# A fused attention and gated-MLP kernel in pairs of tiles: GpSimd makes all seven later sets of weight sums in pair one, and the order of three engines shifts

## The chip, the cores and the metric

One core of one Trainium2 chip. The metric is the device time of one execution in microseconds. TensorE multiplies into PSUM, VectorE, ScalarE and GpSimd work on elements, SP issues transfers, and all run by themselves, tied by semaphores.

## The reference

Three steps on 6016 tokens of 256 channels, in float32:

```
qn, kn = q, k divided by their norms over the tokens;  a = softmax(kn^T qn / tau)     (256 x 256)
x  = v a                                                                              (6016 x 256)
xn = x / sqrt(mean(x^2) + 1e-6) * g;   y = (silu(xn w_gate) * (xn w_val)) w_out       d_ff 1536
out = (h - tanh(h)) w_out2,  h = y w_in2                                              d_ff 2048
```

## The kernel before, in words

**Precision.** A float32 factor is held as a high part rounded to TensorE's fp32r and a low part, the rest. A product is three matmuls: high by high, low by high, high by low. For each operand ScalarE makes the high part (a cast) and VectorE or GpSimd the low part (a subtraction with two inputs in SBUF).

**Stages.** First q and k are read and the attention matrix is made. Then tile zero (512 tokens) goes through both MLPs with plain weights, while weights are loaded and split. Then come five pairs of tiles, and a last short tile.

**A pair** treats two tiles and two blocks of weights at a time with Winograd's form of Strassen's scheme: seven products P1 to P7 of sums of blocks instead of eight. It needs the weights' sums beside the plain weights. They lie in a DRAM buffer "combined" as 20 groups; two groups are one of ten sets. GpSimd makes a set c from raw weights (add_sums: four instructions of 128x256 in place; split_sums: a cast of 128x1024 for the high part, a subtraction of 128x1024 for the low one), SP stores it, and GpSimd's own queue loads each group into one of three slots of "stream" (load_group), two groups ahead: the load for group i+2 waits for P4 of group i-1. The order on GpSimd's queue is that of the program: a load stands behind the set's instructions that come before it.

**Where the sets are made before.** Five (EARLY_SETS) in tile zero, in two slots that lie in "stream"; five in pair one, in two slots in the place of y_ops, adds in an even group and split in the odd one behind it.

**A gated group** (i = 0 to 11 of a pair). TensorE: P1, P5, P2, half a down block of unit k=1 of the group before, P6, P3, the other half, P7, the down block of k=0, P4. P6 adds onto the bank of P1 and so waits for ScalarE's copy of P1 (copy_p1, L1126), P3 likewise for copy_p5 (L1133), P7 for copy_u, the copy of P6 (L1140); P4 waits for c22. VectorE makes c11 = P1 + P2 (L1682), c12 (L1690, from copy_u and P3), c22 (L1701, from copy_p5 and P7), the gate products (L1710) and the low parts h_lo (L1673). ScalarE makes the curves (L1109) and the casts h_hi (L1119). Units k=0 and 1 feed the down product.

**A wide group** (g = 0 to 7) has four units, tanh instead of silu and a difference (L1718) instead of a product. Group g=0 begins with turn: the next pair's x is made (L2037), the gated result y becomes operands (casts L1155, low parts L1745; T4 is the last). In g=1 to 7 the next pair's x is normalised in pieces between the groups' own work: squares (L1031), their sum and transpose, the quad sums (L1355, L1360), the square root on ScalarE (which loads another table and then the first again), scales, differences, casts.

**Order.** All of it is written out by hand, for each engine: gated_group, wide_group, turn, next_x and behind_gated. V_AT and V_LOW_AT name the gated groups in which the next two tiles of v are transposed and split.

Of the kernel before, what the change touches and what calls it, by code (L numbers as in the profile page):

```python
# [36 lines left out]
PARTS = 7  # L37
# [11 lines left out]
Y_DIFFS = (T3, T1, T2, T4)  # L49
V_AT = (5, 8)  # L50
V_LOW_AT = (6, 9)
X_ORDER = (B11, B21, T1, T2, T3, B22, T4)
# [15 lines left out]
def build(nc, q, k, v, tau, w_gate, w_value, w_down, w_up2, w_down2, rms_g, out):  # L68
# [64 lines left out]
    SET_DMAS, RAW_DMAS = 32, 64  # L133
    EARLY_SETS = 5
    set_place = [("gv", c) for c in range(GV)] + [("up2", c) for c in range(UP2)]
# [16 lines left out]
    with ExitStack() as ctx:  # L152
# [181 lines left out]

        raw_loaded = [sem(f"raw_loaded{n}") for n in range(2)]
        combine_step = sem("combine_step")
# [269 lines left out]
        def sums_part(c, h):  # L606

            if c < EARLY_SETS:
                return wg0[:, c % 2, h, :]
            return y_ops[:, h, 2 * (c % 2):2 * (c % 2) + 2, :].rearrange("p j m -> p (j m)")  # L610

        def sums_raw(c):

            if c < EARLY_SETS:
                return stream_in[:, c % 2, BLOCK:]
            return y_in[:, 1, 2 * (c % 2):2 * (c % 2) + 2, :].rearrange("p j m -> p (j m)")

# [17 lines left out]
        def load_raw(eng, c):  # L635

            if c < 2:
                eng.wait_ge(bank_full, before(0, ("value", 2 * c + 1)) + 1)
                eng.wait_ge(plain_stored[c], SET_DMAS)
            elif c < EARLY_SETS or c >= EARLY_SETS + 2:  # L640
                eng.wait_ge(sums_stored[c - 2], SET_DMAS)
            raw = sums_raw(c).rearrange("p (j q n) -> p j q n", j=2, q=4)
            for q in range(4):
                eng.dma_start(raw[:, :, q, :], quarter_of(c, q)).then_inc(raw_loaded[c % 2], 16)

# [4 lines left out]
        def _(sp):  # L650
# [45 lines left out]
            def store_sums(c):  # L696
                sp.wait_ge(combined_ready, c + 1)
                store_set(sp, c, 0, [sums_part(c, h) for h in range(2)], sums_stored[c])
# [38 lines left out]
            load_raw(sp, 2)  # L737
            load_block(11)
            load_block(12)
            store_sums(1)  # L740
            store_plain(6)
            load_raw(sp, 3)
            load_block(13)
            load_block(14)
            store_sums(2)
            store_plain(7)
            load_raw(sp, 4)
            load_block(15)
            store_sums(3)
            load_block(16)  # L750
            store_plain(8)
            store_sums(4)
            store_plain(9)
# [3 lines left out]
            sp.wait_ge(bank_full, BANKS)  # L757
            sp.wait_ge(combined_ready, EARLY_SETS)
            load_raw(sp, EARLY_SETS)
            load_raw(sp, EARLY_SETS + 1)  # L760
            for p in range(1, PAIRS + 1):
                sp.wait_ge(xop_lo, PARTS * p)
                load_v(2 * p + 1, TILE if p < PAIRS else SHORT)
                if p == 1:
                    store_tile(0, 0, out_rows, out_turned, 0)
                    store_sums(EARLY_SETS)
                    load_raw(sp, EARLY_SETS + 2)
                    store_sums(EARLY_SETS + 1)
                    load_raw(sp, EARLY_SETS + 3)
                else:  # L770
                    store_pair(p - 1, 1)
                    store_pair(p - 1, 0)
                if p < PAIRS:
                    sp.wait_ge(v_turned, 2 * p)
                    load_v(2 * p + 2, TILE)
                if p == 1:
                    store_sums(EARLY_SETS + 2)
                    load_raw(sp, EARLY_SETS + 4)
                    store_sums(EARLY_SETS + 3)
                    store_sums(EARLY_SETS + 4)  # L780
            store_pair(PAIRS, 1)
# [9 lines left out]
        def _(pool):  # L791
# [47 lines left out]
            def add_sums(c):  # L839

                raw = sums_raw(c).rearrange("p (j q n) -> p j q n", j=2, q=4)
                pool.wait_ge(raw_loaded[c % 2], RAW_DMAS * (c // 2 + 1))
                for n, (into, a, b, op) in enumerate(((3, 2, 3, ALU.add), (2, 0, 2, ALU.subtract),
                                                      (0, 3, 0, ALU.subtract), (1, 1, 0, ALU.subtract))):
                    if n > 0:
                        pool.wait_ge(combine_step, 4 * c + n)
                    nc.gpsimd.tensor_tensor(raw[:, :, into, :], raw[:, :, a, :], raw[:, :, b, :],
                                            op).then_inc(combine_step, 1)

            def split_sums(c):  # L850
                pool.wait_ge(combine_step, 4 * c + 4)
                nc.gpsimd.tensor_copy(sums_part(c, 0), sums_raw(c)).then_inc(combined_hi, 1)
                pool.wait_ge(combined_hi, c + 1)
                nc.gpsimd.tensor_tensor(sums_part(c, 1), sums_raw(c), f32(sums_part(c, 0)),
                                        ALU.subtract).then_inc(combined_ready, 1)

            def load_group(p, i):

                n = group_base(p) + i
                if n < STREAMED:  # L860
                    if n < 2:
                        pool.wait_ge(sums_stored[EARLY_SETS - 2 + (EARLY_SETS - n) % 2], SET_DMAS)
                    else:
                        pool.wait_ge(bank_full, before(0, ("value", 5)) + 1)
                        pool.wait_ge(plain_stored[2], SET_DMAS)
                elif n < group_base(PAIRS + 1) + STREAMED:
# [20 lines left out]
            def pair(p):  # L887
                for i in range(GROUPS):
                    if p > 1 or i > 0:
                        load_group(*(p, i + 2) if i + 2 < GROUPS else (p + 1, i + 2 - GROUPS))  # L890
                    if p == 1 and i < 2 * (SETS - EARLY_SETS):
                        c = EARLY_SETS + i // 2
                        if i % 2 == 0:
                            add_sums(c)
                        else:
                            split_sums(c)

# [7 lines left out]
        def _(act_e):  # L905
# [255 lines left out]
            def turn(p):  # L1161
# [53 lines left out]
            def gated_group(p, i):  # L1215
                copy_p1(p, i)
                if i > 0:
                    cast_block(p, i - 1, 0)
                elif p > 1:
                    cast_block(p - 1, GROUPS - 1, 2)  # L1220
                copy_p5(p, i)
                if i == 0 and p > 1:
# [3 lines left out]
                if i == V_LOW_AT[1] and p < PAIRS:  # L1226
                    cast_pair_v(2 * p + 2, TILE)
                curve_of(p, i, 0, ACT.Silu)
                copy_u(p, i)
                curve_of(p, i, 1, ACT.Silu)  # L1230
                cast_block(p, i, 1)

            def wide_group(p, i):
# [23 lines left out]
                cast_block(p, i, 3)  # L1257
                if g == 0:
                    if p < PAIRS:
                        act_e.wait_ge(yop_lo, PARTS * p)  # L1260
                        square_x(p, N1)
                    else:
                        last_squares()

# [39 lines left out]
        def _(dve):  # L1304
# [466 lines left out]
            def next_x_first(p, g):  # L1771
                if g == 1:
                    add_pair_squares(p, N1)
                    turn_pair_squares(p, N1)
                if g == 2:
                    add_pair_squares(p, N2)
                    turn_pair_squares(p, N2)
                if g == 4:
                    spread_pair(p)
# [11 lines left out]
            def next_x_second(p, g):  # L1791
                if g == 1:
                    reduce_pair_squares(p, N1)
                if g == 2:
                    reduce_pair_squares(p, N2)
                    pair_quads(p)
# [28 lines left out]
            def gated_group(p, i):  # L1825
# [10 lines left out]
                else:  # L1836
# [4 lines left out]
                    make_c11(p, i)  # L1841
                    low_block(p, i - 1, 0)
                if i == V_AT[0]:
                    turn_v(2 * p + 1, TILE if p < PAIRS else SHORT)
# [4 lines left out]
                if i == V_LOW_AT[1] and p < PAIRS:  # L1849
                    split_pair_v(2 * p + 2, TILE)  # L1850
                make_c12(p, i)
                make_c22(p, i)
# [4 lines left out]
            def wide_group(p, i):  # L1857
# [10 lines left out]
                make_c12(p, i)  # L1868
                less_curve(p, i, 0)
                make_c22(p, i)  # L1870
                less_curve(p, i, 1)
# [49 lines left out]
        def _(pe):  # L1921
# [136 lines left out]
            def pair(p):  # L2058
# [47 lines left out]
                def behind_gated(i):  # L2106
                    part_1(i)
                    part_5(i)
                    part_2(i)
                    if i == 1:  # L2110
                        pe.wait_ge(*(po_turned, outs_base(p) - KC) if p > 1 else (out_turned, KC))
                    down_half_block(p, i - 1, 1, 0)
                    part_6(i)
                    part_3(i)
                    down_half_block(p, i - 1, 1, 1)
                    part_7(i)
# [353 lines left out]
```

## Time and profile before

| | |
|---|---|
| median of 3 runs | 1149.79 us (1149.34 to 1154.0) |
| the profiled execution | 1154.9 us |
| its span | 1153.0 us |
| TensorE matmul, busy | 1117.8 us (97%) |
| VectorE, busy | 888.2 us (77%) |
| ScalarE, busy | 695.2 us (60%) |
| GpSimd, busy | 180.1 us (16%) |

The span runs from the first to the last instruction. Busy is the union of an engine's instructions; matmuls overlap, so a busy TensorE can still be slower than its peak. In the rows, L and a number is the line of the kernel, "w_in" is also the place of the copies and c sums of a group, and "x12" counts instructions merged into one row.

### The profile page before, as it was taken

The numbers are of one execution on the slowest core, as the hardware profiler recorded it, in microseconds if no ns is written. First come the engines' busy times: TensorE is split into PE (matmuls) and PEld (weight loads), VectorE is DVE, ScalarE is ACT, GpSimd is POOL, SyncE is SP. The second block draws the span as 40 slices with busy tenths as digits, with TensorE's granted clock in tenths as the row PEclk, the third lists the DMA queues.
The fourth block names the chain that finished last, engine by engine and source line by source line (L and its number), as shares of the span: only waits on it lengthen the run. The fifth ranks groups of instructions, "written<-read, shape, count | busy, mean of one in ns | idle before, by whom it ended". The sixth has DMA issues, their size and how long they took to land.

```text
span 1153.0 us, 15115 instructions
## 1 busy us (share of the span) xinstructions
PE 1117.8 (97%) x5018; PEld 922.1 (80%) x5018; DVE 888.2 (77%) x1380; ACT 695.2 (60%) x1181; POOL 180.1 (16%) x208
## 2 busy tenths in 40 slices
PE   9999889999999999999999999999999999899998
PEld 8877667777788887788888778888778888678998
DVE  6897987878897667897676888676988666777766
ACT  7845654558675557765566776555877555666222
POOL 4763625520000000000000000000000000000110
PEclk9999999999999999999999999999999999999999
DMA  9759777742236543226543324654232743232652
GB/s 367 263 163 340 267 222 248 225 177 100 84 110 165 165 146 108 90 96 154 163 158 110 110 90 116 178 165 143 77 110 92 178 146 131 89 110 73 145 163 72
DMA packets 142269, 176.10 MB, mean 153 GB/s; under 512 B 92400, under 2 KB 113008, under 8 KB 129392
## 3 DMA queue, kind: packets, MB, share of 16 engines
q0 software_dynamic: 17280, 115.35, 29.8%
q1 hardware_dynamic: 124480, 59.27, 18.2%
q8 instruction: 40, 0.66, 0.2%
q10 hardware_dynamic: 432, 0.52, 0.1%
q14 instruction: 37, 0.30, 0.1%
HBM read 147.98 MB, written 27.13 MB: 152 GB/s over the span
## 4 chain that ended last, share of the span: by engine, by line
PE 84%; DVE 9%; issue 3%; ACT 3%; DMA 1%; SPq 0%; ACTq 0%; DVEq 0%
PE ring L2020 37%; PE out_acc L1997 15%; PE y_acc L1997 15%; PE ring L2172 5%; PE y_acc L1929 2%; DVE h_lo L1673 2%; PE y_acc L2206 2%; PE ring L2037 2%; DVE h_lo L1518 1%; PE y_acc L1939 1%; DVE act L1710 1%; DVE w_in L1701 1%; PE out_acc L2262 1%; PE ring L2188 1%; PE out_acc L2206 1%
## 5 line engine op out<-in xcount | busy, mean ns | idle before, releaser
L2020 PE MATMUL ring<-x_ops,stream 128*128 128x512 f32 x1260 | 317.6, 390 | 1.6 <-DVE w_in L1701 0.8
L2020 PEld LDWEIGHTS ring<-x_ops,stream 128*128 128x128 f32 x1260 | 236.3, 188 | 52.5 <-DVE w_in L1701 2.2
L2020 PE MATMUL ring<-y_ops,stream 128*128 128x512 f32 x840 | 224.2, 395 | 15.5 <-DVE w_in L1701 10.0
L1119 ACT CAST h_hi<-act 128x512 fp32r<-128x512 f32 x280 | 173.7, 620 | 90.9 <-DVE act L1710 88.3
L1109 ACT ACTIVATE act<-w_in 128x512 f32<-128x512 f32 x240 | 151.3, 632 | 124.3 <-DVE w_in L1690 90.0
L1673 DVE TENSOR_TENSOR h_lo<-act,h_hi 128x512 fp32r<-128x512 f32 x280 | 207.6, 741 | 14.0 <-ACT h_hi L1119 13.4
L1997 PE MATMUL out_acc<-h_hi,wd 128*128 128x512 f32 x560 | 205.9, 392 | 4.4 <-DVE h_lo L1673 4.0
L2020 PEld LDWEIGHTS ring<-y_ops,stream 128*128 128x128 f32 x840 | 157.1, 189 | 55.7 <-DVE w_in L1701 14.5
L1997 PE MATMUL y_acc<-h_hi,wd 128*128 128x512 f32 x560 | 201.6, 389 | 0.0
L876 POOL DMA_DIRECT2D stream<-combined x120 | 64.4, 536 | 877.3 <-PE ring L2020 819.6
L1997 PEld LDWEIGHTS out_acc<-h_hi,wd 128*128 128x128 f32 x560 | 105.1, 188 | 31.7 <-DVE h_lo L1673 9.2
L1997 PEld LDWEIGHTS y_acc<-h_hi,wd 128*128 128x128 f32 x560 | 105.2, 188 | 21.9
L1997 PE MATMUL out_acc<-h_lo,wd 128*128 128x512 f32 x280 | 109.2, 390 | 0.0
L1997 PE MATMUL y_acc<-h_lo,wd 128*128 128x512 f32 x280 | 109.0, 389 | 0.0
L1690 DVE TENSOR_TENSOR w_in<-w_in,ring 128x512 f32<-128x512 f32 x100 | 68.2, 682 | 46.5 <-PE ring L2020 43.6
L1126 ACT COPY w_in<-ring 128x512 f32<-128x512 f32 x100 | 58.8, 588 | 74.6 <-PE ring L2020 74.0
L1682 DVE TENSOR_TENSOR w_in<-w_in,ring 128x512 f32<-128x512 f32 x100 | 68.5, 685 | 44.2 <-PE ring L2020 44.2
L1701 DVE TENSOR_TENSOR w_in<-w_in,ring 128x512 f32<-128x512 f32 x100 | 68.5, 685 | 35.9 <-PE ring L2020 34.8
L1718 DVE TENSOR_TENSOR act<-w_in,act 128x512 f32<-128x512 f32 x120 | 82.1, 684 | 11.1 <-ACT act L1109 11.0
L1140 ACT COPY w_in<-ring 128x512 f32<-128x512 f32 x100 | 58.5, 585 | 26.2 <-PE ring L2020 24.7
L997 ACT ACTIVATE act<-ring 128x384 f32<-128x384 f32 (+1 forms) x53 | 28.4, 539 | 68.6 <-PE ring L2172 61.6
L1710 DVE TENSOR_TENSOR act<-ring,act 128x512 f32<-128x512 f32 x60 | 41.5, 691 | 29.2 <-PE ring L2020 29.2
(281 smaller groups left out, 1524.9 us busy)
## 6 DMA issues: line engine op xcount, KB each, us to landing
stream<-combined POOLq DMA_DIRECT2D x100, 1024.0 KB, 5.1
combined<-wg SPq DMA_DIRECT2D x22, 512.0 KB, 6.0
stream<-combined POOLq DMA_DIRECT2D x20, 512.0 KB, 4.0
combined<-y_ops SPq DMA_DIRECT2D x10, 512.0 KB, 3.8
qk_in<-in_k_dram SPq DMA_DIRECT2D x9, 512.0 KB, 9.1
qk_in<-in_q_dram SPq DMA_DIRECT2D x9, 512.0 KB, 10.2
v_in<-in_v_dram SPq DMA_DIRECT2D x72, 64.0 KB, 2.3
combined<-wu SPq DMA_DIRECT2D x8, 512.0 KB, 7.6
```

The lines of the kernel that those rows point to most:

```text
L876: pool.dma_start(stream[:, n % STREAMED, cols], combined[i][:, cols]).then_inc(stream_loaded[n % STREAMED], 16)
L1109: nc.scalar.activation(act[:, curve_slot(i, k), :], src, func).then_inc(curve_ready[k], 1)
L1119: nc.scalar.copy(h_hi[:, unit_slot(i, k), :], block_at(i, k)).then_inc(unit_hi[k], 1)
L1126: nc.scalar.copy(p1_copy, part_bank(i, P1)).then_inc(p1_copied, 1)
L1140: nc.scalar.copy(u_copy, part_bank(i, P6)).then_inc(u_copied, 1)
L1673: nc.vector.tensor_tensor(h_lo[:, slot, :], block_at(i, k), f32(h_hi[:, slot, :]), ALU.subtract).then_inc(unit_lo[k], 1)
L1682: nc.vector.tensor_tensor(c11, p1_copy, part_bank(i, P2), ALU.add).then_inc(c11_ready, 1)
L1690: nc.vector.tensor_tensor(c12, u_copy, part_bank(i, P3), ALU.add).then_inc(c12_ready, 1)
L1701: nc.vector.tensor_tensor(c22, p5_copy, part_bank(i, P7), ALU.add).then_inc(c22_ready, 1)
L1718: nc.vector.tensor_tensor(slot, sum_of(i, k), slot, ALU.subtract).then_inc(unit_made[k], 1)
L1997: ins = nc.tensor.matmul(acc[n][:, d, :], down_weight(kind, f, d, w_part), (h_hi if part else h_lo)[:, slot, :], start=f == 0 and w_part a ...
L2020: ins = nc.tensor.matmul(part_bank(i, part), streamed(group_base(p) + i, s, w_part, at), made[:, 0 if x_part else 1, OPERAND[part], :], st ...
```

## The change

- EARLY_SETS goes from five to three. The three early sets take three slots, so none waits for another's store; each of groups 0 to 2 of pair one waits for its own slot's set.
- Seven sets are made in pair one, one whole set in each of groups 0 to 6, in three slots; the low part in two instructions of 128x512. SP's loads of raw weights and stores of sums follow.
- Gated groups: on TensorE P6 and P3 come ahead of the down block of k=1, which is no longer split. ScalarE does copy_p5 ahead of the cast of k=0, and copy_u ahead of the first curve. On VectorE c12 comes ahead of the work on v. v is turned in groups 7 and 9 (was 5 and 8) and split in 8 and 10 (was 6 and 9).
- Wide half: T4's cast ahead of copy_p5 and copy_u; the squares of the first tile move from the end of group 0 into group 1, of the second from group 1 into 2, and their sums, transposes and reductions one group later; the quad sums move into group 3; c22 comes ahead of the first difference in groups 0 and 3. In pair five the squares stay in group 0.

```
-V_AT = (5, 8)                                   +V_AT = (7, 9)
-V_LOW_AT = (6, 9)                               +V_LOW_AT = (8, 10)
-    EARLY_SETS = 5                              +    EARLY_SETS = 3
 split_sums(c), GpSimd:
-  nc.gpsimd.tensor_tensor(sums_part(c, 1), sums_raw(c), f32(sums_part(c, 0)), ALU.subtract)
+  for r in range(2):
+      half = slice(r * BLOCK // 2, (r + 1) * BLOCK // 2)
+      nc.gpsimd.tensor_tensor(sums_part(c, 1)[:, half], sums_raw(c)[:, half],
+                              f32(sums_part(c, 0)[:, half]), ALU.subtract)
 load_group, n < 3:
-  the waits of two groups on sums_stored[3], [4], of the third on plain_stored[2]
+  pool.wait_ge(sums_stored[n], SET_DMAS)
 pair, GpSimd:
-  if p == 1 and i < 2 * (SETS - EARLY_SETS):    (add_sums in even i, split_sums in odd i)
+  if p == 1 and i < SETS - EARLY_SETS:
+      add_sums(EARLY_SETS + i)
+      split_sums(EARLY_SETS + i)
 turn, ScalarE:
   y_operand(p, T3)
+  y_operand(p, T4)
   copy_p5(p, G)
   copy_u(p, G)
-  y_operand(p, T4)
 next_x, ScalarE:
   if g == 1:
+      act_e.wait_ge(yop_lo, PARTS * p)
+      square_x(p, N1)
+  if g == 2:
       square_x(p, N2)
 gated_group, ScalarE:
   copy_p1(p, i)
+  copy_p5(p, i)
   cast_block(p, i - 1, 0)
-  copy_p5(p, i)
   ...
+  copy_u(p, i)
   curve_of(p, i, 0, ACT.Silu)
-  copy_u(p, i)
 wide_group, ScalarE, end of g == 0:
-  square_x(p, N1) for p < PAIRS
 wide_group, VectorE:
+  if g in (0, 3):
+      make_c22(p, i)
+      less_curve(p, i, 0)
+  else: as before, less_curve(p, i, 0), make_c22(p, i)
 behind_gated, TensorE:
   part_1(i), part_5(i), part_2(i)
-  down_half_block(p, i - 1, 1, 0)
   part_6(i)
   part_3(i)
-  down_half_block(p, i - 1, 1, 1)
+  down_block(p, i - 1, 1)
   part_7(i)
```

## Rows read from the trace of the kernel before

**Rows 1.** The page's chain that ended last: share of the span by engine.

```profile
PE 84%; DVE 9%; issue 3%; ACT 3%; DMA 1%; SPq 0%; ACTq 0%; DVEq 0%
```

**Rows 2.** The chain in order of time, pair two: start us, us, what.

```profile
380.02 2.72 PE ring L2020 x12
```

**Rows 3.** TensorE's waits in 345:526, pair two: us in total, times, longest.

```profile
PE ring L2020 <- DVE w_in L1701: 2.0, 2, 1.1
PE ring L2020 <- ACT w_in L1133: 0.8, 1, 0.8
```

**Rows 4.** The same in 163:252, the gated groups of pair one.

```profile
PE out_acc L1997 <- DVE h_lo L1673: 3.6, 9, 0.7
PE ring L2020 <- DVE w_in L1701: 0.8, 1, 0.8
PE ring L2020 <- ACT w_in L1140: 0.6, 1, 0.6
```

**Rows 5.** The same in 108:163, the end of tile zero.

```profile
PE out_acc L2206 <- DVE h_lo L1518: 5.4, 4, 2.0
```

**Rows 6.** VectorE by line in 112:138: xcount | busy us, mean ns | idle before.

```profile
L1518 DVE TENSOR_TENSOR h_lo<-act,h_hi 128x512 fp32r<-128x512 f32 x7 | 7.5, 1078 | 0.0
...
L1556 DVE TENSOR_TENSOR out_rows<-out_rows 128x512 f32<-128x512 f32 x1 | 1.5, 1521 | 0.0
```

**Rows 7.** VectorE by line in 138:160.

```profile
L1518 DVE TENSOR_TENSOR h_lo<-act,h_hi 128x512 fp32r<-128x512 f32 x9 | 6.1, 677 | 0.0
```

**Rows 8.** GpSimd by line, whole span.

```profile
L847 POOL TENSOR_TENSOR y_in<-y_in 128x256 f32<-128x256 f32 x20 | 19.0, 950 | 17.5 <-DMA y_in<-in_moe_w_val_dram 16.2
...
L854 POOL TENSOR_TENSOR y_ops<-y_in,y_ops 128x1024 fp32r<-128x1024 f32 x5 | 13.7, 2733 | 0.4
...
L852 POOL CAST y_ops<-y_in 128x1024 fp32r<-128x1024 f32 x5 | 5.3, 1051 | 0.0
```

**Rows 9.** GpSimd in order of time: start us, us, what, [idle before].

```profile
133.26 3.23 POOL L854 TENSOR_TENSOR wg<-stream_in,wg 128x1024 fp32r<-128x1024 f32 x1
...
170.22 0.57 POOL L876 DMA_DIRECT2D stream<-combined  x1 [6.83 <-PE ring L2020]
...
171.93 2.74 POOL L854 TENSOR_TENSOR y_ops<-y_in,y_ops 128x1024 fp32r<-128x1024 f32 x1
...
245.02 0.57 POOL L876 DMA_DIRECT2D stream<-combined  x1 [4.43 <-PE ring L2020]
```

**Rows 10.** VectorE in order of time, pair one.

```profile
172.92 2.29 DVE L1673 TENSOR_TENSOR h_lo<-act,h_hi 128x512 fp32r<-128x512 f32 x1
```

**Rows 11.** The loads of line 876 in 160:250, issue to landing.

```profile
DMA to landing us min/median/max: 5.0/5.5/6.9
```

**Rows 12.** Three engines in order of time, gated group 9, pair two.

```profile
417.26 2.88 PE L2020 MATMUL ring<-x_ops,stream 128*128 128x512 f32 x12
...
418.88 0.59 ACT L1126 COPY w_in<-ring 128x512 f32<-128x512 f32 x1 [0.54 <-PE ring L2020]
...
423.68 0.69 DVE L1701 TENSOR_TENSOR w_in<-w_in,ring 128x512 f32<-128x512 f32 x1 [0.38 <-PE ring L2020]
```

**Rows 13.** Three engines in order of time, wide groups 0 and 1, pair two.

```profile
452.39 0.62 ACT L1155 CAST y_ops<-out_rows 128x512 fp32r<-128x512 f32 x1
...
454.85 0.68 DVE L1701 TENSOR_TENSOR w_in<-w_in,ring 128x512 f32<-128x512 f32 x1
...
455.58 1.65 PE L2020 MATMUL ring<-y_ops,stream 128*128 128x512 f32 x6 [1.05 <-DVE w_in L1701]
...
457.90 1.15 ACT L1031 ACTIVATE vt<-xt 128x512 f32<-128x512 f32 x2
...
460.09 0.98 PE L2020 MATMUL ring<-y_ops,stream 128*128 128x512 f32 x3 [0.81 <-ACT w_in L1133]
```

**Rows 14.** Two engines in order of time, wide group 3, pair two.

```profile
480.98 1.28 ACT L1036 ACT_TABLE_LOAD   x1
...
484.67 0.69 DVE L1718 TENSOR_TENSOR act<-w_in,act 128x512 f32<-128x512 f32 x1 [2.20 <-ACT act L1109]
```

More of the change, by code:

```diff
@@ L49 @@
 Y_DIFFS = (T3, T1, T2, T4)
-V_AT = (5, 8)
-V_LOW_AT = (6, 9)
+V_AT = (7, 9)
+V_LOW_AT = (8, 10)
 X_ORDER = (B11, B21, T1, T2, T3, B22, T4)
@@ L333, in build @@
         stored_last = sem("stored_last")
-        raw_loaded = [sem(f"raw_loaded{n}") for n in range(2)]
+        raw_loaded = [sem(f"raw_loaded{n}") for n in range(3)]
         combine_step = sem("combine_step")
@@ L635, in load_raw @@
         def load_raw(eng, c):
-            if c < 2:
+            if c < EARLY_SETS:
                 eng.wait_ge(bank_full, before(0, ("value", 2 * c + 1)) + 1)
                 eng.wait_ge(plain_stored[c], SET_DMAS)
-            elif c < EARLY_SETS or c >= EARLY_SETS + 2:
-                eng.wait_ge(sums_stored[c - 2], SET_DMAS)
+            elif c >= EARLY_SETS + 3:
+                eng.wait_ge(sums_stored[c - 3], SET_DMAS)
             raw = sums_raw(c).rearrange("p (j q n) -> p j q n", j=2, q=4)
             for q in range(4):
-                eng.dma_start(raw[:, :, q, :], quarter_of(c, q)).then_inc(raw_loaded[c % 2], 16)
+                eng.dma_start(raw[:, :, q, :], quarter_of(c, q)).then_inc(raw_loaded[c % 3], 16)
         block = ctx.enter_context(nc.Block())
@@ L765, in _ @@
                     store_tile(0, 0, out_rows, out_turned, 0)
[L766 to L769, printed above, removed]
+                    for c in range(EARLY_SETS, SETS - 3):
+                        store_sums(c)
+                        load_raw(sp, c + 3)
                 else:
@@ L776, in _ @@
                 if p == 1:
[L777 to L780, printed above, removed]
+                    for c in range(SETS - 3, SETS):
+                        store_sums(c)
             store_pair(PAIRS, 1)
@@ L853, in split_sums @@
                 pool.wait_ge(combined_hi, c + 1)
-                nc.gpsimd.tensor_tensor(sums_part(c, 1), sums_raw(c), f32(sums_part(c, 0)),
-                                        ALU.subtract).then_inc(combined_ready, 1)
+                for r in range(2):
+                    half = slice(r * BLOCK // 2, (r + 1) * BLOCK // 2)
+                    nc.gpsimd.tensor_tensor(sums_part(c, 1)[:, half], sums_raw(c)[:, half],
+                                            f32(sums_part(c, 0)[:, half]), ALU.subtract).then_inc(combined_ready, 1)
             def load_group(p, i):
@@ L1257, in wide_group @@
                 cast_block(p, i, 3)
[L1258 to L1263, printed above, removed]
+                if g == 0 and p == PAIRS:
+                    last_squares()
             def pair(p):
@@ L1842, in gated_group @@
                     low_block(p, i - 1, 0)
+                make_c12(p, i)
                 if i == V_AT[0]:
@@ L1868, in wide_group @@
                 make_c12(p, i)
-                less_curve(p, i, 0)
-                make_c22(p, i)
+                if g in (0, 3):
+                    make_c22(p, i)
+                    less_curve(p, i, 0)
+                else:
+                    less_curve(p, i, 0)
+                    make_c22(p, i)
                 less_curve(p, i, 1)
```

49 lines of the change are left out of this document (17 added, 32 removed).

## The prediction

> **What bounds the kernel now.** I read the chain that ended last first: 84% of the span is matmul, 9% VectorE, 3% ScalarE [rows 1]. So the question is where TensorE stands still, and for whom. The chain in order of time gives its pace: 12 matmuls in 2.72 us, 0.2267 us each [rows 2]. A gated group has 33 (21 of seven products, 12 of two down blocks), so it can't take less than 7.48 us; from pair two on it takes just that. Next I read TensorE's waits stage by stage. A matmul is shown 0.39 us long (2.88 for the twelve of [rows 12], less 11 x 0.2267), so a wait shown as w costs w + 0.16.
> - Pair two (pairs three and four alike): 2.0 us for the c22 sums (L1701), 0.8 for the copy of P5 (L1133) [rows 3]: 2.8 + 3 x 0.16 = 3.3 us a pair, all in the wide half.
> - Gated half of pair one: nine waits for h_lo, one for c22, one for the copy of P6 [rows 4].
> - End of tile zero: four waits for h_lo, 5.4 us [rows 5], 6.0 with the 0.16s.
>
> The two last have one cause. In 112:138 the h_lo subtraction takes 1.08 us on average, in 138:160 0.68; a square sum (L1556, both inputs in SBUF) 1.52 [rows 6, 7]. GpSimd makes sets in the first stretch and ends the last at 133.26 + 3.23 = 136.49 [rows 9]. In pair one it can be seen singly: GpSimd's subtraction runs from 171.93 for 2.74 us, to 174.67 [rows 9]; the h_lo that VectorE began at 172.92 ends at 175.21 [rows 10]. VectorE waits for the end of GpSimd's instruction, then needs its 0.54 us. The c sums, which read PSUM, are at 0.69 [rows 12].
>
> **The change part by part.**
> *Tile zero makes three sets, not five.* The two made inside 112:138 go. From the rows: 7 x (1.08 - 0.68) + (1.52 - 0.68, the same shape) = 3.6 us of stretch off VectorE, which is without a pause there; the stage's four waits cost 6.0. I take **4.8**, the middle. SP loses two blocking waits for sums; nothing follows from that.
>
> *Group 0 of pair one.* copy_u moves ahead of the curve of c11. The wait for it, 0.6 [rows 4], goes: **0.8** with the 0.16; nothing, if P3 or c22 is late instead.
>
> *Gated groups of pair one.* GpSimd's ten "stream" loads are released by P4 of the group before, so they show the pace: 170.22 to 245.02 is nine groups in 74.8 us [rows 9], 7.5 above 9 x 7.48. After the change the down block of k=1 stands behind P6 and P3, six matmuls or 1.36 us later; the longest wait there is 0.7 + 0.16. Against it: GpSimd now works through groups 0 to 6 without a rest. A set is 4 x 0.95 + 1.05 + 2.73 = 7.6 us [rows 8], a set a group. Three VectorE instructions a group have both inputs in SBUF (two h_lo, and c22 times its curve, which no set met so far). Each waits for what is left of a GpSimd instruction: 0.5 us on average (half a mean one), 1.37 at most, since the 2.73 is cut in two. The order bears that: h_lo of k=1 gains the 1.36; h_lo of k=0 and c12 run ahead of c22 (which waits for P7 anyhow). I leave 1.0 us of stalls; gain **6.5**, between 7.5 (none left) and a loss of 2 (below).
>
> *GpSimd's own queue.* With the 0.57 of the load a step is 8.2 us against 7.48, so its loads come later from group to group: 6 x 0.7 = 4 us behind in group 7. A load lands in 5.5 us, 6.9 at most [rows 11], and is needed two groups, 15 us, after its due time. It is hidden up to 8 us of lag. Set c is stored some groups before its rows are loaded. SP issues twelve raw loads instead of eight ahead of load_v(3) (some 2 us); v is turned two groups later than before.
>
> *Gated groups of all pairs.* Group 9 of pair two: P4 of the group before starts at 417.26, so P6 can start at 419.98 after the change (12 x 0.2267 on). copy_p1 ends at 419.47 [rows 12]: 0.5 spare. copy_p5, now next on ScalarE, ends some 0.6 later, with P3 due at 420.66. c22 ends at 424.37, 0.37 ahead of P4 (424.74); it waits for P7, which keeps its place. Where v is cast or split, c12 comes about 422.8, the split ends near 423.9, c22 near 424.5: still in time. **0** in pairs two to five.
>
> *Wide groups 0 and 1.* Before, T4's cast is at 452.39, c12 and a difference follow, c22 is at 454.85, P4 at 455.58 instead of 454.37 [rows 13]. T4's cast moved ahead of two copies goes to about 451.0, so c12 is bound by P3, about 453.2; c22 next, but P7 ends at 453.85: P4 at 454.6, 0.95 earlier. What is late next: the difference of c11 moved behind c22 ends at 455.2, its cast 455.8, its h_lo 456.5, where the down block wants it at 456.1; and copy_p5 of group 1 stands behind the cast of k=2, which needs the last difference (about 458.3). Without the squares of 457.90 ahead of it (1.15 us) it ends at 459.45, not 460.03. P3 starts 0.6 earlier than its 460.09. So of 1.21 + 0.97 only **0.6** a pair comes through; 0.2 in pair five, which keeps its squares there: 2.6 in all. Ends: 0 and 10.
>
> *Wide group 3.* c22 waits behind a difference that waits 2.2 us for ScalarE's curve, itself behind two table loads of 1.28 [rows 14]. c22 first needs only P7: the second L1701 wait, 2.0 - 1.05 + 0.16 = 1.1, goes. Moving the quad sums into this group lets the square root start up to 1 us later (they follow c11), which can put the next group's copy_p1 0.5 behind. I take **1.0** in four pairs, all 1.1 in pair five: 5.1. Ends: 2 and 5.7.
>
> **Sum**: 4.8 + 0.8 + 6.5 + 2.6 + 5.1 = 19.8 us off the profiled execution's own 1154.9 (span 1153.0 and 1.9 around it): 1135.1. That execution is 5.1 above the median of the runs, 1149.79, from which the same 19.8 leaves **1130**.
>
> **A rule beside it.** The row shows VectorE waiting for a whole GpSimd instruction [rows 9, 10]. The Trainium skill, "SBUF — State Buffer", section "Who interferes with whom", says the lock works both ways: of a GpSimd instruction that reads SBUF and a VectorE one with two SBUF inputs, the second waits for the first to finish. By that rule GpSimd's set grows by each of VectorE's three, which is the first rival; this trace has it only in the range of GpSimd's adds.
>
> **The rivals.**
> 1. *GpSimd becomes the pace of pair one.* If each of three VectorE instructions costs it 0.55, a step is 8.2 + 1.65 = 9.8 us, and the lag in group 7 is 6 x 2.3 = 14 us, 6 more than is hidden; with the contention in front, pair one keeps all its stalls and adds some 2 us (stalls eat part of the lag, since groups then take longer). For it: the mean add is 0.95 for a quarter of a tile. Against: 7.6 is measured with VectorE at work. Sum 13.3 - 2 = 11.3: **1138.5**.
> 2. *The wide waits go whole*: if casts and copies don't line up as I drew them, all 3.3 a pair is had, 8.7 more: **1121**. Against: the chain from c12 to the last difference is eight VectorE instructions in a row, whatever their order.
> 3. *Slower: P6 and P3 stand on ScalarE's copies.* All 55 gated groups with a down block behind P3 have only 0.5 us between copy_p1 and P6, where a half down block stood between before. If copies come 1.0 later (the cast of k=1, ahead of them on ScalarE, waits for the gate product), each group pays 0.5: 27 us against 13.3 gained elsewhere, **1164**. It decides from 0.74 us of lateness on. Against: that cast ends 0.5 before copy_p1 can start in pairs without GpSimd's sets (ScalarE waits 0.54 for P1 [rows 12]).
> 4. *The waits come back behind the moved instruction*: wide halves gain nothing, pair one half: 4.8 + 0.8 + 3.5 = 9: **1141**.
>
> **How the numbers follow.** Forecast 0.55 (1125 to 1135), rival one 0.2, two 0.1, three 0.06, four 0.09. The low ends of the terms sum to 3.6 + 0 - 2 + 0 + 2 = 3.6 (1146), the high ones to 30 (1120). Range 1120 to 1143: it leaves out rival three and the worst of one and four. A measurement tells 0.5%, 5.7 us, from no change: faster 0.9, same 0.05, slower 0.05.
>
> **What would show it.** Right: h_lo subtractions in 112:138 at 0.68; loads of "stream" 7.5 to 7.7 us apart in groups 1 to 6, GpSimd 3 to 6 us late in group 7 and no wait for it; no TensorE wait for L1701 in wide group 3; in wide group 1 the wait for L1133 still there, shorter. Wrong: waits for L1126 or L1133 in gated groups of pair two; TensorE waiting for "stream" in groups 8 and 9; tile zero ending when it did.

## The result, and the profile after

The changed kernel takes **1132.0 us**, the median of four runs (1131.03 to 1132.96), beside 1150.24 for the kernel before (1149.34 to 1154.0): a ratio of 0.9835, 95% interval 0.9812 to 0.9859. The forecast was 1130, its range 1120 to 1143. The profiled execution after is 1132.96 long, its span 1131.0, against 1154.9 and 1153.0: 21.98 us of span.

Line numbers have moved: products are L2012 (they were L2020), down blocks L1989 (L1997), h_lo L1661 (L1673), c22 L1689 (L1701), the gate product L1698 (L1710), the copy of P5 L1122 (L1133), of the u product L1129 (L1140), the stream load L868 (L876); in tile zero h_lo is L1506 (L1518).

I read the chain that ended last, as [rows 1]. This line of the page after says that matmul holds 90% of it, 84 before, and VectorE 5% instead of 9:

```profile
PE 90%; DVE 5%; issue 2%; ACT 1%; DMA 1%; SPq 1%; DVEq 0%; ACTq 0%
```

So TensorE waits less for VectorE. Where, its waits say, kernel after: first the end of tile zero (107 to 156, answering [rows 5]), then the gated groups of pair one (155.5 to 236, [rows 4]), then pair two (330 to 510, [rows 3]); us in total, times, longest.

```profile
PE ring L2163 <- issue: 1.4, 1, 1.4
PE out_acc L2197 <- DVE h_lo L1506: 1.1, 2, 0.8
...
PE ring L2012 <- DVE w_in L1689: 0.9, 1, 0.9
...
PE ring L2012 <- ACT w_in L1122: 0.5, 1, 0.5
PE y_acc L1989 <- DVE h_lo L1661: 0.4, 1, 0.4
PE ring L2012 <- DVE w_in L1689: 0.2, 1, 0.2
```

Of four waits for h_lo in tile zero two small ones are left (the wait for issue, 1.4, is there before as well). Of eleven waits in pair one's gated groups one is left, in group 0. In pair two 2.8 us of shown waits have become 1.1, and the wait for h_lo is new there.

VectorE by line in the kernel after, 111.5 to 137.5 (as [rows 6]), then 160 to 225, pair one: times | busy us, mean ns | idle before.

```profile
L1506 DVE TENSOR_TENSOR h_lo<-act,h_hi 128x512 fp32r<-128x512 f32 x9 | 6.1, 679 | 0.0
...
L1544 DVE TENSOR_TENSOR out_rows<-out_rows 128x512 f32<-128x512 f32 x1 | 0.7, 687 | 0.0
...
L1661 DVE TENSOR_TENSOR h_lo<-act,h_hi 128x512 fp32r<-128x512 f32 x18 | 17.4, 967 | 0.2
L1698 DVE TENSOR_TENSOR act<-w_in,act 128x512 f32<-128x512 f32 x9 | 9.7, 1076 | 0.9
```

With no set beside it h_lo is at 0.68, and the square sum has gone from 1.52 to 0.69. In pair one h_lo still meets the sets, but takes 0.97 on average; in the kernel before it took 1.60 over 163 to 240. The gate product, which met none before (0.69), now takes 1.08:

```profile
L1673 DVE TENSOR_TENSOR h_lo<-act,h_hi 128x512 fp32r<-128x512 f32 x18 | 28.8, 1602 | 0.0
...
L1710 DVE TENSOR_TENSOR act<-w_in,act 128x512 f32<-128x512 f32 x9 | 6.2, 693 | 0.9
```

GpSimd in order of time, kernel after, from the sets of pair one (as [rows 9]); then one VectorE instruction, and, as the last line, the landing of the stream loads in 155 to 240 (as [rows 11]):

```profile
162.18 0.57 POOL L868 DMA_DIRECT2D stream<-combined  x1 [0.91 <-PE ring L2012]
...
192.26 1.04 POOL L846 CAST y_ops<-y_in 128x1024 fp32r<-128x1024 f32 x1
...
197.25 3.52 POOL L841 TENSOR_TENSOR y_in<-y_in 128x256 f32<-128x256 f32 x4
200.84 1.38 POOL L846 CAST y_ops<-y_in 128x1024 fp32r<-128x1024 f32 x1
202.30 2.87 POOL L850 TENSOR_TENSOR y_ops<-y_in,y_ops 128x512 fp32r<-128x512 f32 x2
205.12 0.57 POOL L868 DMA_DIRECT2D stream<-combined  x1
...
213.70 0.57 POOL L868 DMA_DIRECT2D stream<-combined  x1
214.56 0.53 POOL L868 DMA_DIRECT2D stream<-combined  x1 [0.28 <-PE ring L2012]
...
200.05 1.27 DVE L1661 TENSOR_TENSOR h_lo<-act,h_hi 128x512 fp32r<-128x512 f32 x1
...
DMA to landing us min/median/max: 5.1/5.9/9.0
```

Six steps lie between the loads at 162.18 and 213.70: 8.6 us each. The load of 213.70 comes 6.7 us after P4 of group 6 released it (about 207.0); the next, 0.86 later, waits for TensorE again. The load of 213.70 lands 6.5 us after its issue, at 220.2, and P1 of group 9, which needs it, starts at 221.6: 1.4 us to spare. No matmul waits for "stream".

GpSimd is held up too. The cast at 192.26 took 1.04; the one at 200.84, which began inside VectorE's h_lo of 200.05, took 1.38. In 162 to 215 single adds take 0.74 to 1.20, casts 1.04 to 1.49, halves of the low part 1.29 to 1.75, and every longer one began inside a VectorE instruction with both inputs in SBUF.

Three engines in order of time, wide groups 0 and 1 of pair two, kernel after (as [rows 13]):

```profile
437.35 0.69 DVE L1689 TENSOR_TENSOR w_in<-w_in,ring 128x512 f32<-128x512 f32 x1
...
438.10 1.65 PE L2012 MATMUL ring<-y_ops,stream 128*128 128x512 f32 x6 [0.20 <-DVE w_in L1689]
...
440.17 0.47 PE L1989 MATMUL y_acc<-h_hi,wd 128*128 128x512 f32 x1 [0.42 <-DVE h_lo L1661]
440.94 0.85 PE L2012 MATMUL ring<-y_ops,stream 128*128 128x512 f32 x3
...
441.86 0.62 ACT L1108 CAST h_hi<-act 128x512 fp32r<-128x512 f32 x1 [0.52 <-DVE act L1706]
442.39 0.58 ACT L1122 COPY w_in<-ring 128x512 f32<-128x512 f32 x1
443.02 0.97 PE L2012 MATMUL ring<-y_ops,stream 128*128 128x512 f32 x3 [0.53 <-ACT w_in L1122]
```

P4's wait is 0.20 instead of 1.05, but TensorE soon stops for h_lo, and then for the copy of P5, which stands behind a cast that waited 0.52 for VectorE's last difference. The restart has its own price: three products take 0.97 after the stop and 0.85 without one. So a wait shown as w costs about w + 0.27, not the w + 0.16 of the prediction.

The gain by stage, from where each stage's first matmul stands in the two profiles (tile zero up to pair one's first product, 162.96 to 155.53; gated halves; wide halves), beside the forecast's terms:

| stage | forecast | measured | a second pair of profiles |
|---|---|---|---|
| tile zero | 4.8 | 7.4 | 5.7 |
| gated half of pair one | 0.8 + 6.5 | 7.8 | 7.6 |
| gated halves of pairs two to five | 0 | -0.5 | -0.5 |
| wide halves of pairs one to five | 2.6 + 5.1 | 7.3 | 7.2 |
| sum | 19.8 | 22.0 | 20.0 |

The second pair are the runs e9_changed_again and e10_before_again below.

### The profile page after: what moved, and what is told of

Same layout as the page of the kernel before. It is cut to its first block, busy times and chain, and to the rows that moved or that the text cites. A ratio compares the mean times of both kernels' runs of the same rounds, so it can differ in the third digit from the quotient of the medians.

```text
span 1131.0 us, 15126 instructions
## 1 busy us (share of the span) xinstructions
PE 1112.3 (98%) x5018; PEld 921.1 (81%) x5018; DVE 877.0 (78%) x1380; ACT 694.8 (61%) x1181; POOL 181.1 (16%) x218
## 4 chain that ended last, share of the span: by engine, by line
PE 90%; DVE 5%; issue 2%; ACT 1%; DMA 1%; SPq 1%; DVEq 0%; ACTq 0%
PE ring L2012 41%; PE out_acc L1989 17%; PE y_acc L1989 16%; PE ring L2163 6%; PE y_acc L2197 2%; PE y_acc L1921 2%; PE ring L2029 2%; PE y_acc L1931 1%; DVE act L1706 1%; PE ring L2179 1%; PE out_acc L2253 1%; DVE h_lo L1506 1%; DMA qk_in<-in_q_dram 1%; PE out_acc L2197 1%; DVE h_lo L1661 0%
## 5 line engine op out<-in xcount | busy, mean ns | idle before, releaser
L2012 PE MATMUL ring<-x_ops,stream 128*128 128x512 f32 x1260 | 308.7, 390 | 0.9 <-DVE w_in L1689 0.9
L2012 PEld LDWEIGHTS ring<-x_ops,stream 128*128 128x128 f32 x1260 | 235.7, 188 | 52.0 <-DVE w_in L1689 3.0
L2012 PE MATMUL ring<-y_ops,stream 128*128 128x512 f32 x840 | 223.9, 394 | 5.5 <-ACT w_in L1122 2.8
L1661 DVE TENSOR_TENSOR h_lo<-act,h_hi 128x512 fp32r<-128x512 f32 x280 | 196.7, 703 | 13.5 <-ACT h_hi L1108 11.5
L1989 PE MATMUL y_acc<-h_hi,wd 128*128 128x512 f32 x560 | 202.0, 390 | 2.1 <-DVE h_lo L1661 2.1
L868 POOL DMA_DIRECT2D stream<-combined x120 | 64.3, 535 | 852.2 <-PE ring L2012 787.8
L1989 PE MATMUL out_acc<-h_hi,wd 128*128 128x512 f32 x560 | 195.8, 390 | 0.8 <-DVE h_lo L1661 0.4
L2012 PEld LDWEIGHTS ring<-y_ops,stream 128*128 128x128 f32 x840 | 157.2, 189 | 44.9 <-ACT w_in L1122 5.0
L1989 PEld LDWEIGHTS y_acc<-h_hi,wd 128*128 128x128 f32 x560 | 105.1, 188 | 25.8 <-issue 4.1
L1989 PEld LDWEIGHTS out_acc<-h_hi,wd 128*128 128x128 f32 x560 | 105.1, 188 | 24.6 <-DVE h_lo L1661 2.8
L1689 DVE TENSOR_TENSOR w_in<-w_in,ring 128x512 f32<-128x512 f32 x100 | 68.7, 687 | 58.1 <-PE ring L2012 56.7
L1989 PE MATMUL out_acc<-h_lo,wd 128*128 128x512 f32 x280 | 109.0, 389 | 0.0
L1989 PE MATMUL y_acc<-h_lo,wd 128*128 128x512 f32 x280 | 109.0, 389 | 0.0
L1115 ACT COPY w_in<-ring 128x512 f32<-128x512 f32 x100 | 58.7, 587 | 64.9 <-PE ring L2012 63.7
L1129 ACT COPY w_in<-ring 128x512 f32<-128x512 f32 x100 | 58.7, 587 | 30.0 <-PE ring L2012 28.7
L1122 ACT COPY w_in<-ring 128x512 f32<-128x512 f32 x100 | 58.7, 587 | 6.1 <-PE ring L2012 0.7
```

The costliest lines, as they stand in the source:

```text
L868: pool.dma_start(stream[:, n % STREAMED, cols], combined[i][:, cols]).then_inc(stream_loaded[n % STREAMED], 16)
L1115: nc.scalar.copy(p1_copy, part_bank(i, P1)).then_inc(p1_copied, 1)
L1661: nc.vector.tensor_tensor(h_lo[:, slot, :], block_at(i, k), f32(h_hi[:, slot, :]), ALU.subtract).then_inc(unit_lo[k], 1)
L1689: nc.vector.tensor_tensor(c22, p5_copy, part_bank(i, P7), ALU.add).then_inc(c22_ready, 1)
L1989: ins = nc.tensor.matmul(acc[n][:, d, :], down_weight(kind, f, d, w_part), (h_hi if part else h_lo)[:, slot, :], start=f == 0 and w_part a ...
L2012: ins = nc.tensor.matmul(part_bank(i, part), streamed(group_base(p) + i, s, w_part, at), made[:, 0 if x_part else 1, OPERAND[part], :], st ...
```

## The experiments

**The set part alone.** The sets as changed (three early, seven in pair one, low halves in two instructions, v two groups later); all orders of work as before.

```
-V_AT = (5, 8)                 +V_AT = (7, 9)
-EARLY_SETS = 5                +EARLY_SETS = 3
...
 def gated_group(p, i):        # ScalarE, VectorE and TensorE: as before
```

> Only the part on the sets (three early, seven in groups 0 to 6 of pair one, low part in halves, v turned in 7 and 9); all orders of TensorE, ScalarE and VectorE as before. Theory (GpSimd's stretch of VectorE is taken out of tile zero, and in pair one it is the order that hides it): tile zero gains its whole term, the wide halves nothing (7.3 us less than after), and pair one keeps part of its waits for h_lo, 7.8 to 8.1 us a group in groups 1 to 7: 1140 to 1144. Rival (halving GpSimd's subtraction alone frees pair one): 7.5 us a group, 1138 to 1140. Rival (GpSimd becomes the pace): over 8.4 a group, 1145 or more.

Measured: 1143.54, beside 1151.81 for the kernel before, ratio 0.9931 (0.9912 to 0.9949). TensorE's waits in 155.5 to 237:

```profile
PE out_acc L1986 <- DVE h_lo L1662: 2.6, 6, 0.6
PE ring L2009 <- DVE w_in L1690: 0.8, 1, 0.8
PE ring L2009 <- ACT w_in L1129: 0.6, 1, 0.6
```

Pair one keeps six waits for h_lo and the wait for the u copy, and its gated half is 5.0 us longer than after the whole change (3.2 shown and seven times 0.27 are 5.1); the wide halves keep all of theirs, 1.6 a pair. As the theory had it, the set part alone clears tile zero, and makes seven sets where five were made without adding waits; it does not clear pair one.

**The orders alone.** All the edits of order on ScalarE, VectorE and TensorE; sets, and the places of v, as before.

```
 part_2(i)
+part_6(i)
+part_3(i)
 if i == 1:
     pe.wait_ge(...)
-down_half_block(p, i - 1, 1, 0)
-part_6(i)
-part_3(i)
-down_half_block(p, i - 1, 1, 1)
+down_block(p, i - 1, 1)
...
 (and the edits of gated_group, wide_group, next_x, next_x_first)
```

> Only the orders of TensorE, ScalarE and VectorE as changed; sets as before (five early, five in pair one, one low instruction of 2.73 us). Theory: tile zero keeps its loss, the wide halves gain 7.3, and pair one's waits for h_lo (all under 0.9) are hidden by the 1.36 us that the down block of k=1 stands later: loads of stream 7.5 to 7.6 apart, 1136 to 1139. Rival (the waits need the halved subtraction too): pair one still at 8 us a group or more, 1141 to 1143.

Measured: 1141.14, ratio 0.9904 (0.9886 to 0.9922). The waits in 155.5 to 237 (the first line is tile zero's, whose end falls into the window), and VectorE's h_lo in 160 to 225:

```profile
PE out_acc L2208 <- DVE h_lo L1517: 1.6, 2, 0.8
PE ring L2023 <- DVE w_in L1700: 1.5, 2, 0.9
...
L1672 DVE TENSOR_TENSOR h_lo<-act,h_hi 128x512 fp32r<-128x512 f32 x16 | 24.8, 1550 | 0.0
```

h_lo is as slow as before (1.55) and yet no wait of TensorE for one is shown in pair one: the 1.36 us that the moved down block leaves is enough for h_lo of k=1 even behind an uncut 2.7 us instruction. The down block of k=0 does start 0.05 to 0.30 late behind its h_lo in five groups, with the restarts 1.2 us. And c22 is late in group 5, where v is turned, and in group 9, where it is split, each time behind an h_lo that took 2.3 us beside a set's subtraction: 0.66 at 205.80 and 0.67 at 237.18, which lies just behind the window (the line's 0.9 is group 0's, which every kernel here has). It missed its expectation on the slow side, and its time lies in the rival's range: the uncut instruction does still cost, though not at the down block of k=1 that both had in view. Tile zero's loss was expected; what was not is that the gated half of pair one is 3.3 us longer than after the whole change, 1.9 of it those two waits for c22 and 1.2 those late starts. The parts add up: 0.69% and 0.96% make 1.65%, and the whole change is 1.65%, each good to about 0.2%.

**The low part in one instruction.** The changed kernel with GpSimd's subtraction over all 1024 columns, as before.

```
-for r in range(2):
-    half = slice(r * BLOCK // 2, (r + 1) * BLOCK // 2)
-    nc.gpsimd.tensor_tensor(sums_part(c, 1)[:, half], ...
+nc.gpsimd.tensor_tensor(sums_part(c, 1), sums_raw(c), f32(sums_part(c, 0)), ...
 (and the counts that SP waits for)
```

> The changed kernel with the low part of each set in one instruction of 128x1024 again. Theory (the order of TensorE has 1.8 us spare for h_lo of k=1, which two waits for a 2.7 us instruction only now and then exceed): h_lo in pair one longer by some 0.2 us on average, but TensorE waits 0 to 2 us more in all: 1132 to 1134. Rival (the halves are what makes seven sets bearable): 0.5 to 1 us in each of seven groups, 1136 to 1139.

Measured: 1135.49, ratio 0.9861 (0.984 to 0.9883); the gated half of pair one is 4.3 us longer than after the change. Its waits in 155.5 to 237, the gate product in 160 to 225, and one group in order of time:

```profile
PE ring L2010 <- ACT w_in L1113: 2.5, 6, 0.7
...
L1696 DVE TENSOR_TENSOR act<-w_in,act 128x512 f32<-128x512 f32 x9 | 16.3, 1813 | 0.9
...
175.35 2.40 POOL L848 TENSOR_TENSOR y_ops<-y_in,y_ops 128x1024 fp32r<-128x1024 f32 x1
176.04 2.26 DVE L1696 TENSOR_TENSOR act<-w_in,act 128x512 f32<-128x512 f32 x1
...
178.34 0.63 ACT L1106 CAST h_hi<-act 128x512 fp32r<-128x512 f32 x1 [3.50 <-DVE act L1696]
178.87 0.57 ACT L1113 COPY w_in<-ring 128x512 f32<-128x512 f32 x1
179.50 1.67 PE L2010 MATMUL ring<-x_ops,stream 128*128 128x512 f32 x6 [0.30 <-ACT w_in L1113]
```

GpSimd's subtraction ends at 177.75, the gate product 0.55 later at 178.30; the cast of k=1 waits for it, the copy of P1 stands behind the cast, and P6 needs the copy. That is the path of rival three, on seven groups at most instead of 55. My theory looked to h_lo and missed both the place and the size; the time came out between its range and the rival's. It was not chance: GpSimd's step and TensorE's group run so nearly in step that the long instruction falls on the gate product in six groups running, 2.2 to 2.7 us each (the three others of the nine, at 0.7, met none). Six waits of 0.3 to 0.7 make 2.5, and six times 0.27 the rest: 4.1.

**TensorE's old order of the down block.** The changed kernel with half a block back between P2 and P6.

```
-part_6(i)
-part_3(i)
 if i == 1:
     pe.wait_ge(...)
-down_block(p, i - 1, 1)
+down_half_block(p, i - 1, 1, 0)
+part_6(i)
+part_3(i)
+down_half_block(p, i - 1, 1, 1)
```

> The changed kernel with TensorE's old order in gated groups (half a down block ahead of P6 and P3, the other half behind). Theory (that order has only about 0.5 us spare for h_lo of k=1): 0.3 to 0.6 us in each of groups 1 to 7 of pair one, 3 to 5 us: 1134.5 to 1137; pairs two to five unchanged. Rival (the halved subtraction and ScalarE's order do it): 1132, no wait for h_lo.

Measured: 1138.73, ratio 0.9891 (0.9872 to 0.991). Waits in 155.5 to 237:

```profile
PE out_acc L1989 <- DVE h_lo L1661: 2.9, 6, 0.6
...
```

Six waits come back: 2.9 and six times 0.27, 4.5 of the 5.3 us by which the gated half of pair one is longer. Pairs two to four lose 0.6 each without a wait that is shown: in groups 7 to 10, where v is turned or split, P4 starts 0.05 late behind the c22 sum and pays the restart of 0.11. That these pairs stay unchanged did not hold, and the time is above its range. So the moved down block is what hides the contention that is left. Without it halving the instruction isn't enough; with it, and a set spread over two groups, no wait for h_lo of k=1 is left even behind an uncut instruction (e2_orders_alone); with a set in every group the uncut one costs 4.3 us, by way of the gate product (e3_low_in_one).

**A fifth of a set more for GpSimd.** One more cast (1.04 to 1.56 us) in each of the seven sets of pair one, into the place that the first has just written; its result is the same.

```
 nc.gpsimd.tensor_copy(sums_part(c, 0), sums_raw(c)).then_inc(combined_hi, 1)
+if c >= EARLY_SETS:
+    pool.wait_ge(combined_hi, 2 * c + 1 - EARLY_SETS)
+    nc.gpsimd.tensor_copy(sums_part(c, 0), sums_raw(c)).then_inc(combined_hi, 1)
...
```

> The changed kernel with the cast of every set of pair one done twice, one more GpSimd instruction of 1.05 us a set, seven in all; nothing waits for it but GpSimd itself. In the changed kernel GpSimd's load in group 7 goes out 6.7 us after its P4. Theory (that lag is hidden up to some 9 us, then TensorE stands for stream): the lag grows by 6 to 8 us to 13 or 15, of which 4 to 6 are not hidden: TensorE waits for stream's transfers in groups 6 to 9, 1136 to 1138. Rival (what GpSimd does costs only through VectorE's waits, its queue is slack): 1132 to 1133.5, no wait for stream.

Measured: 1141.84, ratio 0.9915 (0.9902 to 0.9929), some 10 us behind the changed kernel. GpSimd's last loads, TensorE's waits in 155 to 245, and the engines' busy time in 229 to 235 (us, then PE, PEld, DVE, ACT, POOL busy, granted clock, DMA share, GB/s):

```profile
212.31 0.57 POOL L873 DMA_DIRECT2D stream<-combined  x1
...
221.76 1.10 POOL L873 DMA_DIRECT2D stream<-combined  x2
...
PE ring L2017 <- DMA stream<-combined: 7.0, 3, 4.4
...
229.00:235.00 6.00, 4.67 (x13) 3.69 (x14) 1.02 (x2) 1.69 (x3) 0.00 (x0) 0.72 1.06 409
```

A step of 9.7 us instead of 8.6 puts the loads past what two groups hide: 7.0 and three times 0.27, 7.8 us of stops. Behind the stop of 4.4 us the granted clock falls to 0.72 over this stretch, eight matmuls 0.2 longer: 1.6 us more, together 9.4 of the 9.8 by which the gated half of pair one is longer. The mechanism held, my price of it was too low. It also shows how thin the margin of the change is: group 9's weights land 1.4 us before they are needed after six steps, some 0.2 us a step, and 1.1 us more a step went well past that.

**Four edits of the wide half**, each on the changed kernel, in TensorE's waits in pair two (332 to 508). First, c22 ahead of the difference in wide group 3 only; second, the copy of P5 ahead of the cast of k=2 in wide group 1; third, the copies of P5 and of the u product both ahead, and tile zero's second up2 block split one unit earlier; fourth, the first together with both copies ahead (no change to tile zero).

```
 make_c12(p, i)
-if g in (0, 3):
+if g == 3:                       # first and fourth
     make_c22(p, i)
...
+if g == 1:                       # second: copy_p5 alone
+    copy_p5(p, i)
+    copy_u(p, i)
+    cast_block(p, i - 1, 2)
...
-LATE = {... 11, G + 1, G + 4, ...}
+LATE = {... 11, G, G + 4, ...}   # third
```

> The changed kernel with c22 ahead of the first difference in wide group 3 only, not in group 0. Theory (group 0 is bound by the chain of VectorE and ScalarE from c12 to the cast of k=2, whichever comes first): P4 waits 1.2 instead of 0.36, but the down block behind it no longer waits 0.6, and P3 of group 1 starts within 0.3 us of the same time: 1131.5 to 1133.5. Rival (each instruction earlier is time had): 0.85 a pair, 1136 to 1137.

> The changed kernel with copy_p5 ahead of the cast of k=2 in wide group 1. Theory (the last wait of 0.7 before P3 goes, and turns into a wait of P7 for copy_u, which still stands behind that cast and the squares on ScalarE): the wait for L1122 gone, a new one for the copy of P6 of 0.6 to 0.9: 1131 to 1132.5, nothing gained. Rival (the wait just goes): 0.7 to 0.8 a pair, 1128 to 1129.

> The changed kernel with copy_p5 and copy_u ahead of the cast of k=2 in wide group 1, and in tile zero the split of the second block of up weights one unit earlier (its wait of 1.45 is the longest left there). Theory: 0.7 to 0.8 in each of five pairs and 1 to 1.6 in tile zero: 1126.5 to 1128.5. Rival (next in line is the cast of k=2, and VectorE's low part of it, which holds up c12 of group 1): 1130 to 1131.5.

> The changed kernel with copy_p5 and copy_u ahead of the cast of k=2 in wide group 1, and c22 ahead of the first difference in wide group 3 only. Theory (the chain in group 0 is then neither lengthened by c22 nor followed by late copies): one wait of 0.9 a pair left in groups 0 and 1 where the changed kernel has 2.0: 5 to 6 us less than the changed kernel beside it, 1126 to 1127.5. Rival (with the copies early c22's place decides, as P4 is the only wait left): 1128 to 1129.5.

Measured: 1130.54 (ratio 0.9818, 0.9805 to 0.983), 1129.96 (0.981, 0.9797 to 0.9823), 1128.9 (0.9802, 0.9789 to 0.9815) and **1126.88** (0.9779, 0.9761 to 0.9796). Waits of the first, the second and the fourth:

```profile
PE ring L2012 <- DVE w_in L1689: 0.7, 1, 0.7
PE ring L2012 <- ACT w_in L1122: 0.4, 1, 0.4
```

```profile
PE y_acc L1992 <- DVE h_lo L1664: 0.4, 1, 0.4
PE ring L2015 <- ACT w_in L1129: 0.2, 1, 0.2
PE ring L2015 <- DVE w_in L1692: 0.2, 1, 0.2
```

```profile
PE ring L2018 <- DVE w_in L1695: 0.7, 1, 0.7
```

The first shows that c22 ahead of the difference in wide group 0 is no gain: P4's wait grows by 0.52 without it, but the new stop for h_lo goes and the one for P5's copy shrinks, 0.2 us a pair better on balance, where I had expected no gain. The second turns the wait for the copy of P5 into a shorter one for the copy behind it: 0.5 a pair, where I had expected nothing. With both copies ahead (third) neither is waited for, 0.9 a pair; its edit in tile zero took away the wait for issue and gained nothing, since h_lo's waits there grew; the third run stayed just above its range. The fourth has a single stop shown in the wide half, 0.72 + 0.27 at P4, 1.06 a pair better than the changed kernel. It is the fastest of all that ran.

**Both kernels again**, unaltered, with profiles, to see what of 18 or 22 us is the change's.

> The changed kernel unaltered, beside the next two on one chip. 1131 to 1133; the gain of the medians, 18 us, and not the 22 that the two profiles show.

> The kernel before unaltered, for a second profile. If the 4 us by which the first profile's 22.0 exceed the 18.2 of the medians are the first profile's own (its clock fell for 8 matmuls near 160, worth 1.6 us, and its execution is 5 above the median), this one shows the same waits of pair one and of the wide halves and differs before 163 us alone; else the stages differ all over.

Measured: 1131.34 and 1151.53, against 1152.43 for the kernel before beside them; 0.9817 (0.9798 to 0.9835) and 0.9997 (0.9984 to 1.001). I had expected some 18 us; it is 21, so that fell. The profiles agree in pair one and in the wide halves within 0.2 us and differ by 1.7 in tile zero. TensorE's waits for h_lo in 107 to 161, kernel before again, and one of its windows (us, busy of PE, PEld, DVE, ACT and POOL with counts, granted clock, DMA share, GB/s):

```profile
PE out_acc L2206 <- DVE h_lo L1518: 3.7, 4, 2.0
...
132.00:136.00 4.00, 4.00 (x12) 2.83 (x10) 4.00 (x3) 2.12 (x5) 3.59 (x2) 0.57 0.94 353
```

and the same window, and the one behind the last waits, in the first profile of before:

```profile
132.00:136.00 4.00, 3.02 (x12) 2.17 (x12) 4.00 (x4) 3.42 (x7) 3.92 (x2) 1.00 1.06 375
...
159.00:163.00 4.00, 3.79 (x10) 2.98 (x11) 2.08 (x4) 0.00 (x0) 2.74 (x4) 0.57 0.82 204
```

Each has, in this stretch, one fall of the clock behind waits for h_lo, at another place; eight matmuls there take 0.2 us longer, 1.6 in all. In both profiles after, the granted clock is 1.00 from 107 to the end of tile zero.

## Why the prediction was right

*Tile zero*, 4.8 forecast, 7.4 and 5.7 measured. The cause held: h_lo at 0.68 in 111.5 to 137.5, and the waits of 2.0 and 1.7 there are gone. But the prediction gave all four waits this one cause. Those of 0.78 and 0.84 stand at 157 and 159, where GpSimd makes no set and h_lo is at 0.68 already [rows 7]; 0.21 and 0.85 of them are left. The size was off. From 116 on, the profile before holds four stops, 5.4 + 4 x 0.27 = 6.5 us, and 1.6 of matmuls at the low clock; after, two stops are left, 1.6. That makes 6.5, and another 0.43 was already there at 116; the last 0.5 is in no wait that is shown. Less the slow matmuls the two pairs gave 5.8 and 4.1, on either side of the forecast. I had priced the stops a little low, taken the middle of 3.6 and 6.0, and had no term for the clock.

*Group 0 of pair one and the gated groups*, 7.3 forecast, 7.8 and 7.6 measured. The 1.0 of stalls that I left did not come: in groups 1 to 11 no wait of TensorE is shown. What a VectorE instruction waits on average is 0.29 (h_lo) and 0.39 (gate product), not 0.5. e4_old_down_order shows that the 1.36 of the moved down block hides what h_lo waits, e3_low_in_one that the halving keeps the gate product in time, and e1_sets_alone that the set part without the orders keeps six waits.

*GpSimd's queue*: a step of 8.6 us instead of 8.2, 6.7 behind in group 7 instead of 4 (I had said 3 to 6). The stream loads are 8.6 apart and not the 7.5 to 7.7 that I had named as a sign: that was a slip, since they wait for GpSimd and not for P4 once it lags. It was hidden, as forecast, but barely: the 8 us that the prediction allowed, less 6.7, leave 1.3, and the trace has 1.4; e5_extra_cast went past it. The Trainium skill, "SBUF — State Buffer", section "Who interferes with whom", lets whoever issues first hold the shared pair and block the other. This case agrees, both ways: VectorE's wait is plain in [rows 9, 10], GpSimd's in the cast of 200.84, 0.34 longer than that of 192.26. Rival one put 1.65 us of such waits on top of a step of 8.2, but the 7.6 of a set was measured with VectorE at work and held some already; the step is 0.4 longer, and the lag of 14 us did not come.

*Gated halves of pairs two to five*: 0 forecast, 0.5 lost over four halves in both pairs of profiles, 0.35 of it in pair four. There 0.2 stand at 737.38, where P4 starts 0.03 late behind the c22 sum and pays the restart; the rest I can't place. No wait for a copy is shown in pair two's.

*Wide groups 0 and 1*, 0.6 a pair, and *wide group 3*, 1.0: 1.5 a pair measured in all, 1.1 in pair five against 1.3. In groups 0 and 1 it went as drawn: P4 0.85 earlier (0.95 forecast), h_lo late next, the copy of P5 still waited for behind the cast of k=2. In group 3 TensorE has no wait for c22 any more, although the two table loads are still there: c22 starts when P7 is done. These two lines of pair two, ScalarE and VectorE in the kernel after, answer to [rows 14]:

```profile
463.90 1.28 ACT L1025 ACT_TABLE_LOAD   x1
...
466.41 0.69 DVE L1689 TENSOR_TENSOR w_in<-w_in,ring 128x512 f32<-128x512 f32 x1 [0.73 <-PE ring L2012]
```

*The rivals.* The second (all wide waits go) failed on the chain from c12 to the last difference, as said; but part of it was ScalarE's order: with the two copies moved and c22 back behind the difference in group 0, e11_copies_c22 has 1.06 of the 3.3 us a pair more. The third did not happen in this form and did in e3_low_in_one. The fourth did not happen: pair one's gain came whole, and the wide halves' nearly.

*The absolute time.* 19.8 taken from the profiled execution of before left 1135.1, and 5.1 off for the median 1130. The sum was right within 2.2 us in the one pair of profiles and 0.2 in the other, in part because its errors cancel: tile zero gave 2.6 and 0.9 more than forecast, the gated halves of pairs two to five 0.5 less, the wide halves 0.4 and 0.5 less. The medians differ by 18.2 in the first comparison and 21.1 in the last, so how near 1130 came to a median of four is in part luck.

What the executions spread by goes with the granted clock that was recorded with each. Of the kernel before (1147.6 to 1154.9 over all that have a clock on record) ten at 1.000 average 1150.1 and nine at 0.994 to 0.996 average 1154.3; of the changed kernel (1130.18 to 1132.96) two at 1.000 average 1130.5 and two at 0.997 average 1132.8. At 1.000 the two are 19.6 apart, beside a sum of 19.8. No run set the clock, so that it causes the spread is not shown; 4 us are left among the executions of before at 1.000, and these stay open.

## What to carry to other kernels

Before a GpSimd instruction is moved next to VectorE work, list the VectorE instructions with both inputs in SBUF and who waits for each: the long instruction costs what the worst of them has no slack for, and cutting it in two together with one block of TensorE work put between producer and consumer took away every wait shown in groups 1 to 11. An engine that lags its own releases is free until the lag passes the buffers ahead of it, so measure that margin, in us a step. Where a stage is bound by a chain that changes engines, look at what stands ahead of a copy on the last engine: here two copies moved ahead of one cast took away one of a pair's three remaining stops, and with c22 back in its old place in group 0 another.

## What the runs showed of the hardware that was not expected

- A stop of TensorE costs more than its idle time: 0.16 until the modelled end and 0.11 at the restart, and, behind some stops, matmuls 0.43 us apart instead of 0.2267, eight of them, which is the lower of the two clock levels (1.2 GHz). It fell behind one stop of 4.4 us (0.72 over 229 to 235 in e5_extra_cast), and behind waits of 0.78 and 0.84 at 157 and 159 in one profile of before but, in the other, behind one of 2.0 at 131, not behind the same waits. In 84 to 90, behind a wait of 2.0 to 2.5 us, it is 0.72 to 0.74 in three of the four profiles of the two kernels and 1.00 in the fourth (e9_changed_again).
- VectorE's gate product beside a 2.40 us GpSimd subtraction took 2.26 us, 0.55 of it after that one's end; beside halves of 1.29 to 1.75 us its mean was 1.08 instead of 1.81. GpSimd's own cast of 1.04 us took 1.38 when it began inside VectorE's instruction.
- GpSimd's DMA of weights landed in 9.0 us at most in pair one with seven sets made there, 6.9 before with five [rows 11].
